# The first 128 rows of expert 0 picked by one-hot products, and expert 0 in 128-row tiles

## The edit

The rows of blocks 0 to 7 that go to places 0 to 127 of expert 0 are no longer read back from DRAM. VectorE compares each row's place with 0..127 and writes eight one-hot matrices (`pick`); TensorE multiplies each with its block of X and sums the products in one bank (`gather`, 8 matmuls of 128x388), between the steps of the second routing phase. These 128 rows are run at once as a tile of their own, number 0. Rows of later blocks never take one of those places (`floor`). All further rows of expert 0 go in tiles of 128, at least one such tile. In a 128-row tile the rows are the stationary operand of the first product and w1 is the moving one, 512 columns at a time; the hidden values come out untransposed and are turned by eight transposes. The pieces of expert 0's low weights are made in attention's last blocks, expert 1's during the two first 128-row tiles; the tails of zeros are written one expert further ahead. The tile counts in `meta` become 16-bit. Expert 2's weights are loaded after the hidden values of the second tile rather than at the start of the first.

```diff
+            fill_tail(1)
+            sp.wait_ge(s_fill[0], 16)
+            for ph, (a, b) in enumerate(PHASES):
+                sp.wait_ge(s_scat[ph], 16 * (b - a))
+            sp.dma_start(xrow[:, 1, :], xsort[P:2 * P, 0:D]).then_inc(m_first, 16)
+            sp.wait_ge(s_early, 1)
+            sp.sem_inc(m_in, 32)
...
-                        i * MT + e * CAP, e * CAP, e * CAP + TOK,
+                        i * P + P if e == 0 else i * MT + e * CAP, e * CAP, e * CAP + TOK,
                         skip_runtime_bounds_check_because="an expert's tiles begin before its rows end"))
+                if e + 2 < E:
+                    fill_tail(e + 2)
                 if e + 1 < E:
-                    fill_tail(e + 1)
-                    sp.wait_ge(s_fill, 16 * (e + 2))
+                    sp.wait_ge(s_fill[(e + 1) % 2], 16 * ((e + 1) // 2 + 1))
...
+                if NT - POOL_CK <= i < NT:
+                    split_lo(pool, 0, i - NT + POOL_CK)
+                if i == NT:
+                    split_lo(pool, 0, CK - 2)
...
             for ph in range(NPH):
                 scatter(ph)
             for c in range(POOL_CK):
-                split_lo(pool, 0, c)
+                split_lo(pool, 1, c)
 
             pool.sem_inc(m_free, 2)
+            pool.wait_ge(m_y, XR + 1)
+            pool.dma_start(ysort[0:P, :], yrow[:, 0, 0, :]).then_inc(m_st, 16)
...
+                    if e == 0:
+                        pool.dma_start(ysort[bass.ds(tile_start(rows[e], i, P), P), :],
+                                       yrow[:, bass.ds(n % 2, 1), 0, :].rearrange("p o d -> p (o d)")).then_inc(m_st, 16)
+                        return
...
+            def first_half_hi():
+                act.copy(xT[:, 0, :, 0:P], bank[0][:, 0:D].rearrange("p (q t) -> p q t", q=KD)).then_inc(m_xh, 1)
+            def half_relu(n, x):
+                if x == 0:
+                    act.wait_ge(m_o, n * WT + WT)
+                act.wait_ge(m_g, n * NU + (x + 1))
+                q = slice(x * KF // 2, (x + 1) * KF // 2)
+                act.activation(hrow[:, q, P:MT], bank[HB[x]][:].rearrange("p (f t) -> p f t", t=P), ACT.Relu).then_inc(m_h, 1)
+            def half_hi(n, x):
+                act.wait_ge(m_g, n * NU + (x + 3))
+                q = slice(x * KF // 2, (x + 1) * KF // 2)
+                act.copy(hT[:, 0, q, 0:P], bank[HB[x + 2]][:].rearrange("p (f t) -> p f t", t=P)).then_inc(m_h, 1)
+            act.wait_ge(s_early, 1)
+            act.copy(yrow[:, 0, 0, :], bank[1][:, 0:ROW]).then_inc(s_arow, 1)
             act.wait_ge(s_st, NT - B)
             act.wait_ge(s_rk, NT)
             act.wait_ge(m_t, 2)
-            xT_hi()
+            first_half_hi()
+            split_hi(act, 1, 0)
+            split_hi(act, 1, 1)
+            half_relu(0, 0)
+            split_hi(act, 1, 2)
+            half_relu(0, 1)
+            half_hi(0, 0)
+            half_hi(0, 1)
+            split_hi(act, 1, 3)
+            tiles, before, _, behind, more = expert_regs(act)
+            split_hi(act, 1, 4)
+            act.wait_ge(m_t, 3)
+            first_half_hi()
+            split_hi(act, 1, 5)
             for e in range(E):
                 def tile(i, starts, ends=False):
                     n = before[e] + i
+                    if e == 0:
+                        half_relu(n, 0)
+                        half_relu(n, 1)
+                        half_hi(n, 0)
+                        half_hi(n, 1)
+                        if starts:
+                            split_done(act, e)
+                            load_weights(act, e + 2)
+                        act.wait_ge(m_t, n + 3)
+                        xT_hi()
+                        return
...
+                if i in (NT - 4, NT - 3):
+                    split_lo(dve, 0, i - NT + 6)
+                if i == NT + 1:
+                    split_lo(dve, 0, CK - 1)
...
+                    dve.wait_ge(s_rk, NT)
+                    dve.wait_ge(s_ks, NT - B)
+                    dve.tensor_tensor(pick[:], ec[:, 0:EARLY].unsqueeze(2).broadcast_to([P, EARLY, P]),
+                                      slot[:].unsqueeze(1).broadcast_to([P, EARLY, P]), ALU.is_equal).then_inc(s_pick, 1)
+                    dve.tensor_scalar(ahead[:], inc[0][0:1, 0, EARLY:EARLY + 1], float(P), None, ALU.min)
+            def first_half_lo():
+                dve.tensor_tensor(xT[:, 1, :, 0:P], bank[0][:, 0:D].rearrange("p (q t) -> p q t", q=KD),
+                                  xT[:, 0, :, 0:P].bitcast(F32), ALU.subtract).then_inc(m_x, 1)
+            def half_lo(n, x):
+                dve.wait_ge(m_h, n * NU + (x + 3))
+                q = slice(x * KF // 2, (x + 1) * KF // 2)
+                dve.scalar_tensor_tensor(out=hT[:, 1, q, 0:P], in0=bank[HB[x + 2]][:].rearrange("p (f t) -> p f t", t=P), scalar=0.0,
+                                         in1=hT[:, 0, q, 0:P].bitcast(F32), op0=ALU.max, op1=ALU.subtract).then_inc(m_l, NU // 2)
...
+            dve.sem_inc(m_y, XR)
+            dve.wait_ge(m_xh, 1)
+            first_half_lo()
...
-            dve.wait_ge(s_scat, 16 * NT)
-            for c in range(POOL_CK, CK):
-                split_lo(dve, 0, c)
-            dve.sem_inc(m_y, XR)
-            tiles, before, _, behind, more = expert_regs(dve)
...
+            half_lo(0, 0)
+            half_lo(0, 1)
+            split_lo(dve, 1, 2)
+            split_lo(dve, 1, 3)
+            tiles, before, _, behind, more = expert_regs(dve)
+            dve.wait_ge(m_xh, 2)
+            first_half_lo()
+            dve.wait_ge(m_o, WT + WT)
+            dve.tensor_scalar(yrow[:, 0, 0, 0:D], bank[YB[0]][:, 0:D], yrow[:, 0, 0, D:D + 1], None, ALU.mult).then_inc(m_y, 1)
+            split_lo(dve, 1, 4)
+            split_lo(dve, 1, 5)
...
+                    if e == 0:
+                        half_lo(n, 0)
+                        half_lo(n, 1)
+                        dve.wait_ge(m_xh, n + 2)
+                        xT_lo()
+                        scale_y(n, 1)
+                        return
...
+            def gather(a, b):
+                if a == 0:
+                    pe.wait_ge(s_pick, 1)
+                for j in range(a, b):
+                    last = pe.matmul(bank[1][:, 0:ROW], pick[:, j, :], X[:, j, :], start=(j == 0), stop=(j == EARLY - 1))
+                if b == EARLY:
+                    last.then_inc(s_early, 1)
...
+                if i == NT + 1:
+                    gather(1, 2)
...
+                if i == NT:
+                    gather(0, 1)
+            gather(2, 4)
             code_rows(1)
+            gather(4, 6)
             expert_columns(1)
             counts(1)
+            gather(6, EARLY)
...
+            def first_half_transpose(rows):
+                for q in range(KD):
+                    last = pe.transpose(bank[0][:, q * P:(q + 1) * P], rows[:, q * P:(q + 1) * P], ident[:])
+                last.then_inc(m_t, 1)
+            pe.wait_ge(s_arow, 1)
+            first_half_transpose(yrow[:, 0, 0, :])
...
+            def half_first(n):
+                w1h, _ = matrices(0)
+                half = F // 2
+                for x in range(2):
+                    for q in range(KD):
+                        last = product(bank[HB[x]][:], [xT[:, z, q, 0:P] for z in range(2)],
+                                       [w1h[z][:, q, x * half:(x + 1) * half] for z in range(2)], q == 0, q == KD - 1)
+                    last.then_inc(m_g, 1)
+                for x in range(2):
+                    pe.wait_ge(m_h, n * NU + (x + 1))
+                    for k in range(KF // 2):
+                        last = pe.transpose(bank[HB[x + 2]][:, k * P:(k + 1) * P], hrow[:, x * KF // 2 + k, P:MT], ident[:])
+                    last.then_inc(m_g, 1)
+            def half_second(n):
+                _, w2h = matrices(0)
+                for f in range(KF):
+                    if f % (KF // 2) == 0:
+                        pe.wait_ge(m_l, n * NU + NU // 2 * (f // (KF // 2) + 1))
+                    last = product(bank[YB[0]][:, 0:D], [hT[:, z, f, 0:P] for z in range(2)],
+                                   [w2h[z][:, f, :] for z in range(2)], f == 0, f == KF - 1)
+                last.then_inc(m_o, WT)
+            split_done(pe, 0)
+            pe.wait_ge(m_x, 1)
+            half_first(0)
+            tiles, before, _, behind, more = expert_regs(pe)
+            half_second(0)
             pe.wait_ge(m_first, 16)
-            moe_transpose()
+            first_half_transpose(xrow[:, 1, :])
...
+                    if e == 0:
+                        half_first(n)
+                        pe.wait_ge(m_c, n + 2)
+                        moe_transpose()
+                        pe.wait_ge(m_y, n + XR)
+                        half_second(n)
+                        return
```

More of the change, by code:

```diff
@@ L24 @@
 I32 = mybir.dt.int32
+U16 = mybir.dt.uint16
 ALU = mybir.AluOpType
@@ L112, in program @@
         region = sb("region", [P, E])
+        floor = sb("floor", [P, E])
+        units = sb("units", [1, E])
```

(48 more changed lines are left out.)

38 lines of the change are left out of this document (21 added, 17 removed).

## The computation

```python
# 1: linear attention with decay, 8 heads of 48
y[t] = r[t] @ (state + (u * k[t]) v[t]^T);  state = w * state + k[t] v[t]^T
# 2: mixture of 8 experts, one expert per token, in order of tokens
fresh_e = argmax(logits[b, s])
e = fresh_e if s == 0 or local_gate[b, s] < 0.5 else prev_e
h = np.maximum(x[b, s] @ w1[e], 0.0)          # 384 -> 1024
out[b, s] = p[e] * (h @ w2[e])                # 1024 -> 384
# 3: layer norm and MLP, 384 -> 1536 -> 384, with a residual
ch = np.maximum(xn @ w_ch1, 0.0) @ w_ch2;  return x + ch
```

## Baseline

| what | value |
|---|---|
| median of three runs (lowest to highest) | 407.34 us (405.76 to 407.97) |
| span of the profiled execution | 403.2 us |
| PE busy | 371.2 us (92%) |
| DVE busy | 218.5 us (54%) |
| ACT busy | 146.4 us (36%) |
| POOL busy | 135.4 us (34%) |

### One profiled run, no edit

How to read it: one execution, slowest core, us unless ns; L and a number is a source line. 1 busy time by engine, 2 the same in 40 slices (tenths; PEclk the granted TensorE clock), 3 DMA queues, 4 the chain that set the end, 5 groups by cost and what they waited for, 6 DMA issues and landing times.

```text
span 403.2 us, 7428 instructions
## 1 busy us (share of the span) xinstructions
PE 371.2 (92%) x2792; PEld 344.3 (85%) x2792; DVE 218.5 (54%) x410; ACT 146.4 (36%) x296; POOL 135.4 (34%) x134
## 2 busy tenths in 40 slices
PE   7899999601999999999999999999999999999993
PEld 7788888501999999999999998889988899888993
DVE  6987668568275563737556696973224632233010
ACT  1556667400446373544637364521012310122000
POOL 5999872474506153260615210501100001000010
PEclk9999999955899999999999999999999999999998
DMA  6999950154958767495652702400000000100000
GB/s 195 401 399 387 381 221 2 62 198 146 383 170 343 262 250 286 163 369 180 260 199 78 274 3 51 149 2 20 29 31 0 2 20 21 39 1 2 20 36 24
DMA packets 17017, 61.06 MB, mean 151 GB/s; under 512 B 2128, under 2 KB 9808, under 8 KB 14672
## 3 DMA queue, kind: packets, MB, share of 16 engines
q10 hardware_dynamic: 2592, 29.89, 19.7%
q1 hardware_dynamic: 11952, 22.72, 16.3%
q0 software_dynamic: 2432, 7.92, 5.1%
HBM read 49.42 MB, written 11.10 MB: 150 GB/s over the span
## 4 chain that ended last, share of the span: by engine, by line
PE 86%; POOL 3%; DMA 2%; issue 2%; DVE 2%; SPq 2%; ACT 1%; DVEq 0%; ACTq 0%; POOLq 0%
PE bank L1233 24%; PE bank L1235 24%; PE bank L1234 23%; POOL xsort L523 3%; PE bank L1154 2%; PE bank L1182 2%; PE bank L1176 2%; PE bank L1195 2%; DMA vn<-in_rows_v 2%; PE bank L1213 1%; PE bank L1206 1%; PE bank L1245 1%; PE bank L1228 1%; PE bank L1164 1%; DVE split L373 1%
## 5 line engine op out<-in xcount | busy, mean ns | idle before, releaser
L368 ACT CAST split<-raw 128x1024 fp32r<-128x1024 f32 (+1 forms) x60 | 59.3, 1006 | 0.0
L1233 PE MATMUL bank<-xT,split 128*128 128x256 f32 x192 | 55.2, 287 | 3.8 <-DVE xT L936 3.8
L373 DVE TENSOR_TENSOR split<-raw,split 128x1024 fp32r<-128x1024 f32 (+1 forms) x40 | 53.1, 1349 | 3.6 <-DMA xsort<-X,cpos 1.8
L1235 PE MATMUL bank<-xT,split 128*128 128x256 f32 x192 | 55.0, 286 | 0.0
L1234 PE MATMUL bank<-xT,split 128*128 128x256 f32 x192 | 55.0, 286 | 0.0
L602 POOL DMA_INDIRECT out<-orow,cpos x12 | 11.7, 974 | 127.1 <-DVE orow L1065 127.1
L373 POOL TENSOR_TENSOR split<-raw,split 128x1024 fp32r<-128x1024 f32 (+1 forms) x20 | 46.8, 2363 | 11.4 <-ACT split L368 11.3
L1233 PE MATMUL bank<-split,h2T 128*128 128x384 f32 x144 | 48.6, 338 | 0.0
L1235 PE MATMUL bank<-split,h2T 128*128 128x384 f32 x144 | 48.2, 335 | 0.0
L1234 PE MATMUL bank<-split,h2T 128*128 128x384 f32 x144 | 48.2, 334 | 0.0
L729 ACT ACTIVATE h2T<-bank 128x512 fp32r<-128x512 f32 x36 | 21.5, 598 | 72.8 <-PE bank L1235 70.7
(11 more groups left out here) (163 smaller groups left out, 683.4 us busy)
## 6 DMA issues: line engine op xcount, KB each, us to landing
raw<-in_wexp ACTq DMA_DIRECT2D x16, 1536.0 KB, 9.1
tin<-in_rkT SPq DMA_DIRECT2D x12, 512.0 KB, 6.9
kr<-in_rows_kr SPq DMA_DIRECT2D x12, 384.0 KB, 7.5
raw<-in_wch ACTq DMA_DIRECT2D x2, 2304.0 KB, 9.5
xsort<-zeros SPq DMA_DIRECT2D x8, 388.0 KB
X<-xsort SPq DMA_DIRECT2D x8, 388.0 KB, 6.1
ysort<-yrow POOLq DMA_DIRECT2D x8, 388.0 KB, 7.2
X<-ysort SPq DMA_DIRECT2D x3, 776.0 KB, 6.1
```

The source lines that it names most:

```text
L368: act.copy(hi, src).then_inc(s_hi, 1)
L373: eng.tensor_tensor(lo, src, hi.bitcast(F32), ALU.subtract).then_inc(s_lop if c < POOL_CK else s_lod, 1)
L1233: pe.matmul(dst, stationary[0], moving[0], start=first, stop=False)
L1235: return pe.matmul(dst, stationary[1], moving[0], start=False, stop=last)
```

## Forecast, written ahead of the run

TensorE bounds the kernel almost everywhere but idles between routing and experts; 8.5 us gained there, less 0.5 to 1.5 us for picks and pieces and up to 1 us for late weights, net about 7: 400.5 us, range 396.5 to 404.5.

## On the chip

Change in run time: +0.67%.

The changed kernel takes 410.17 us against 406.42 us (medians over 19 executions of each); the ratio is 1.0067, with a 95% interval of 1.0046 to 1.0089. It is slower. Two of the changed kernel's 19 executions were far slower (541.88 and 949.97 us, for a cause that no trace here shows); the ratio is formed over the other 17 and is not the quotient of the two medians, which is 1.009. The profiled execution has a span of 406.6 us, against 403.2 us before.

The account below looks back on a forecast made before the run.

Parts of the forecast that it names:

- Pieces and picks in attention's last blocks: In attention's last blocks: the picks and the low-part pieces of weights moved there cost 0.5 to 1.5 us.
- My way to a slower kernel: Attention's end delayed 3 us, early tile at half clock, late weights stalling experts 1 and 2: 12 us lost, 411 us, 0.05.
- About 1 us exposed between a 128-row tile's two products: In each 128-row tile: relu, transposes, high and low part stand between the two products, about 1 us exposed.
- The clock: Early tile: the first of its products run at half clock, 2 to 3 us extra.
- The second tile: Expert 0's next 128 rows: transposes and splits 1.7 us, start near 101, end near 111.5 us, against near 120 before.
- A 128-row tile's terms: Each 128-row tile: half the columns 8.8 us, eight transposes 0.9 us, about 1 us exposed; estimated 10.5 us.
- Half the work of expert 0 moved ahead of the scattered rows: Between routing and experts: early tile fills TensorE's idle time, ends at 98 to 101 us; expert 0 ends 8.5 us earlier.
- Late weights of expert 2: In expert 1: expert 2's weights, loaded some 8 us later, may stall ScalarE by up to 1 us.

## Afterwards

### Why the prediction was wrong

The forecast was 400.5 us, by moving half of expert 0's work into TensorE's idle time between attention and the experts; measured were 410.17 us, 0.67% slower than before. The main cause: the change also moved the making of the weights' low parts (pieces of 128x1024, 2.35 us each on GpSimd and 1.2 us on VectorE), and GpSimd's pieces met VectorE instructions on the path that sets the end. They did so twice: expert 0's pieces in attention's last blocks, and expert 1's at the tile counts. With the three pieces that GpSimd makes for expert 0 placed elsewhere (two back to back behind block 10's product, where VectorE works from PSUM, one on VectorE) and every other part of the change kept, both meetings were gone from the profile but for 0.4 us, and the kernel took 401.9 us, 8.3 us less, 1.1% faster than before.

- **Pieces and picks in attention's last blocks: forecast 0.5 to 1.5 us lost.** This is the step that failed first. The second routing phase (blocks 8 to 11) came 5.5 us later (84.39 instead of 78.87 us), and the early tile's products started at 92.02 us instead of near 87 us. I priced the pieces as work on engines with room. Their cost is what they lock out: beside GpSimd's pieces a comparison of the routing took 1.67 instead of 0.22 us, and a product of attention's last block 2.28 instead of 0.55. TensorE idled behind that and worked at 1.2 GHz from 78 to 82 us. With GpSimd's three pieces left out the kernel took 402.3 us, with VectorE's three left out 409.3 us, and with one picking matmul of eight 409.8 us: neither VectorE's pieces nor the picking matmuls carry the loss. With only the last of GpSimd's three moved to VectorE it took 404.5 us. With all three placed well the phase came 0.7 us later than before: the price of 0.5 to 1.5 us is right for pieces that meet nobody. My way to a slower kernel, at 411 us and with a chance of 0.05, had this delay at 3 us but no mechanism for it.
- **About 1 us exposed between a 128-row tile's two products.** In the early tile it was 5.24 us. Expert 1's pieces on GpSimd (4.69 us for two) held a 1x8 instruction on VectorE for 5.09 us, and with it the tile counts and the hidden values' low part. With these pieces put behind the counts the kernel took 406.2 us, 4.0 us less, and the wait was 1.97 us in its profile: even undisturbed the term is about 2 us, twice what I gave it.
- **The clock.** I allowed 2 to 3 us for a first product at half clock. That product ran at 2.4 GHz (18 matmuls from 92.02 to 96.2 us). The second one, behind the idle time, got 1.2 GHz for its first 4 us and took 6.1 instead of 4.2 us. That the extra 1.9 us are near what I allowed is luck: it is another product, and another idle time.
- **The second tile: start near 101, end near 111.5 us.** Its products started at 110.67 us, and expert 0 ended near 123.4 us. Of the 12.7 us between (forecast 10.5), 1.9 were a wait for the copy of expert 1's rows, which GpSimd made only after it had stored the early tile's rows and loaded its registers. A 128-row tile's terms (8.8, 0.9 and 1 us) add to 10.7 us, of which I made 10.5. Expert 0 ended 11.9 us later than forecast: 5.0 us arose ahead of the first product, about 4 in the early tile (17.0 instead of some 13 us, the clock included), 2.2 in the second tile, the rest between them.
- **Half the work of expert 0 moved ahead of the scattered rows.** This step holds in its direction: the change with well placed pieces is faster than the kernel before, at 401.9 us within my range of 396.5 to 404.5 us, and moving the pieces without an early tile is no gain (410.3 us). What the early tile is worth alone is not measured, since that last run met a wait of its own: a write of zeros took 10.24 us beside a load of weights. The gain over the kernel before is about 4 us and not 7, since the chain of small steps is exposed as well (in the profile of the 401.9 us kernel 2.2 us between the early tile's products, 2.3 us for the copy, and a granted clock of 0.59 and 0.57 in the 4 us behind them).
- **Late weights of expert 2: up to 1 us.** They were asked for 16.8 us later than before (116.51 instead of 99.68 us), not 8. In the changed kernel TensorE did not wait for them, as expert 1 was late itself. With GpSimd's registers loaded ahead of its store, so that expert 1 began at 113.64 instead of 118.33 us, TensorE stood 3.0 us in expert 1, and the kernel took 411.5 us.

The lock between the two engines is shown by the rows: the VectorE instructions of two SBUF inputs that began beside a piece ended only when it had ended, at most 0.4 us behind it for the short ones and about 1 us behind it for VectorE's own pieces, and those that read PSUM (where TensorE writes its products), such as the masking of the scores (1.28 us for two, with GpSimd at work beside it or not), did not stretch. The Trainium skill says the same in "SBUF — State Buffer", section "Who interferes with whom": "A DVE instruction with two SBUF inputs contends with a GpSimd instruction that reads SBUF". By that rule an instruction of any size waits for the whole of the other; the trace agrees, with 5.09 us for eight elements, and goes further: this one was held over two GpSimd pieces in a row. The kernel before has it as well: of VectorE's four pieces (7.51 us) the first took 4.11 us, beside GpSimd's two, which ran until 95.1 us, and the others 1.21 us each. I read those 7.51 us as work and not as a wait.

### What to carry to other kernels

Before work is moved into idle time of GpSimd or VectorE, list what the other of the two does in that stretch and from where it reads: two pieces of 2.35 us cost the smallest instruction of a chain 5 us here. Put the long GpSimd pieces where VectorE reads PSUM or where its result is not awaited, and look at small instructions with a long duration first when a profile disappoints. When a bulk load is moved, look for the small transfers it will run beside: here the same 3 MB load delayed the scattered rows at one place, expert 1's rows at a second, and its own pieces at a third.

### What the runs showed of the hardware that had not been expected

- Loads of tile counts into registers took longest where the DMA engines were full: ScalarE stood 3.28 us for them in the run that loads expert 2's weights before the early rows are copied (pieces placed), 1.15 us with that load moved behind the second tile's rows, and 0.84 to 0.87 us in four other runs; TensorE waited 4.79 us in the first and 2.26 us, for VectorE, in the second. Only the coincidence is shown; the cause is not.
- A write of 388 KB of zeros took 10.24 us beside a load of 3 MB asked for 0.5 us after it (in the kernel before with only its pieces moved); the median of such writes in the kernel after is 4.1 us.
- The lock works the other way too: GpSimd's issue of a scatter took 2.15 us beside VectorE's making of the picks (1.23 us), and, in the 401.9 us kernel, 2.27 us beside VectorE's two pieces (2.34 us), against 0.96 us for most others.
- Executions of one kernel differ by several microseconds: 17 of the changed kernel's 19 ran from 406.16 to 412.06 us. One thing that differs is whether the tile counts meet GpSimd's pieces: they did in the profile of the changed kernel, and did not in that of the run with GpSimd's registers loaded first, whose instructions are the same up to there. That this makes the spread is not shown, and it is not all: a kernel with the pieces placed still ran from 402.47 to 409.49 us.
